# The router's logits from turned float32 rows as stationary quarters, in all chunks of tokens

## What was changed

Steps 0 to 3 of the first two chunks now copy the turned tile once, in float32, into `yt` (ScalarE the even tiles, VectorE the odd ones), where before ScalarE wrote the high part of each and VectorE the low part. Step 4 forms the logits as the last chunk does: for each of 4 tiles and 4 blocks of the model width, 4 quarters of 32 columns of `yt` are stationary and the 16 columns of `wr` move, 64 matmuls in all. The step with the 8 matmuls of 512 columns and the step that turned the result back with 32 small matmuls are gone, with the split router weights; all later steps come one piece earlier.

```diff
@@ -146,8 +146,6 @@
         zeros = alloc(ctx, "zeros", [P, DM], F32)
         noise_sb = alloc(ctx, "noise_sb", [P, TILES, E], F32)
         wr = alloc(ctx, "wr", [P, DC, 2 * E], F32)
-        wr_split = alloc(ctx, "wr_split", [P, DC, 4 * E], F32R)
-        both_halves = alloc(ctx, "both_halves", [4 * E, 2 * E], F32)
         base = alloc(ctx, "base", [P, E], F32)
         more_rounds = alloc(ctx, "more_rounds", [P, 1], I32)

@@ -307,10 +305,6 @@
         yt_ready = sem("yt_ready")
         yt_act = sem("yt_act")
         yt_dve = sem("yt_dve")
-        wr_high = sem("wr_high")
-        wr_ready = sem("wr_ready")
-        lt_ready = sem("lt_ready")
-        lt_act = sem("lt_act")
         logits_ready = sem("logits_ready")
         softplus_ready = sem("softplus_ready")
         gap_ready = sem("gap_ready")
@@ -373,9 +367,7 @@
                 if m < HEADS:
                     prep[f"{use} {m}"] = len(prep)

-        AT_TURNED = TPC
-        AT_LOGITS = TPC + 1
-        YT_LAST = TPC * (CHUNKS - 1)
+        AT_LOGITS = TPC
         AT_SELECT = AT_LOGITS + 1
         AT_GAP = AT_LOGITS + 2
         AT_RANKS = AT_LOGITS + 3
@@ -386,15 +378,6 @@

         FAR = 4096
         assert FAR >= CAP and CT + CAP <= 2 * CT and TPC == DC
-
-        def turned_rows(p, j=None):
-
-            cols = bass.ds(p * CT, CT) if j is None else bass.ds(p * CT + j * P, P)
-            return xt_hi[:, :, cols], xt_lo[:, :, cols]
-
-        def turn_tile(at):
-
-            return psum[:, at].rearrange("p (c t) -> p c t", t=P)

         def row_hi(j):

@@ -1008,35 +991,17 @@

                     pe.wait_ge((y_act, y_dve)[f % 2], LEAD + 2 * p + f // 2 + 1)
                     if f:
-                        pe.wait_ge(yt_dve, TPC * p + f)
+                        pe.wait_ge((yt_dve, yt_act)[f % 2], 2 * p + (f + 1) // 2)
                     turn_rows(f, 7)
-                elif f == AT_TURNED:
-                    turned_logits(p)
                 elif f == AT_LOGITS:
-                    logits_back(p)
+                    wait_apart(pe, pe_passed, slots_ready, LEAD + p)
+                    wait_apart(pe, pe_passed, yt_act, 2 * p + TPC // 2)
+                    wait_apart(pe, pe_passed, yt_dve, 2 * p + TPC // 2)
+                    for j in range(TPC):
+                        last = logits(j, j, 6)
+                    last.then_inc(logits_ready, 1)
                 elif f == AT_RANKS:
                     ranks(p, 6)
-
-            def turned_logits(p):
-
-                pe.wait_ge(wr_ready, 2)
-                pe.wait_ge(yt_dve, TPC * (p + 1))
-                hi, lo = turned_rows(p)
-                for c in range(DC):
-                    mm(psum[0:4 * E, 7], wr_split[:, c], hi[:, c], start=(c == 0), stop=False)
-                    last = mm(psum[0:4 * E, 7], wr_split[:, c], lo[:, c], start=False, stop=(c == DC - 1))
-                last.then_inc(lt_ready, 1)
-
-            def logits_back(p):
-
-                wait_apart(pe, pe_passed, slots_ready, LEAD + p)
-                wait_apart(pe, pe_passed, lt_act, p + 1)
-                for j in range(TPC):
-                    for first in range(0, P, QUAD):
-                        last = mm(psum[first:first + QUAD, 6, j * 2 * E:(j + 1) * 2 * E],
-                                  yt[0:4 * E, 0, j * P + first:j * P + first + QUAD], both_halves[:],
-                                  start=True, stop=True)
-                last.then_inc(logits_ready, 1)

             def ranks(p, at):

@@ -1051,17 +1016,14 @@
                               start=(i == 0), stop=(i == TPC - 1))
                 last.then_inc(rank_ready, 1)

-            def logits(p, j, held, at):
-                if j == 0:
-                    pe.wait_ge(slots_ready, LEAD + p)
-                pe.wait_ge((yt_act, yt_dve)[j % 2], YT_LAST + j // 2 + 1)
+            def logits(j, held, at):
+
                 for c in range(DC):
                     for first in range(0, P, QUAD):
                         last = mm(psum[first:first + QUAD, at, j * 2 * E:(j + 1) * 2 * E],
                                   yt[:, held, c * P + first:c * P + first + QUAD], wr[:, c],
                                   start=(c == 0), stop=(c == DC - 1))
-                if j == TPC - 1:
-                    last.then_inc(logits_ready, 1)
+                return last

             pe.wait_ge(small_in, ALL_IN)

@@ -1083,7 +1045,9 @@
                     pe.wait_ge((y_act, y_dve)[f % 2], LEAD + 2 * p + f // 2 + 1)
                     turn_rows(f, 4 + f)
                 for f in range(TPC):
-                    logits(p, f, f, LAST)
+                    pe.wait_ge((yt_act, yt_dve)[f % 2], 2 * p + f // 2 + 1)
+                    last = logits(f, f, LAST)
+                last.then_inc(logits_ready, 1)
                 pe.wait_ge(sx_in, 2 * DMA)
                 pe.wait_ge(rest_cleared, 1)
                 idle_rows(8, FULL)
@@ -1296,11 +1260,9 @@
             def route(p, f):

                 if f < TPC:
-                    act.wait_ge(yt_ready, TPC * p + f + 1)
-                    copy(turned_rows(p, f)[0], turn_tile(7), ACT.Copy).then_inc(yt_act, 1)
-                elif f == AT_TURNED:
-                    act.wait_ge(lt_ready, p + 1)
-                    copy(yt[0:4 * E, 0], psum[0:4 * E, 7], ACT.Copy).then_inc(lt_act, 1)
+                    if f % 2 == 0:
+                        act.wait_ge(yt_ready, TPC * p + f + 1)
+                        copy(yt[:, f], psum[:, 7], ACT.Copy).then_inc(yt_act, 1)
                 elif f == AT_LOGITS:
                     nc.scalar.preload_act_table_set(EXP_AND_LN)
                     softplus(p, 6)
@@ -1353,9 +1315,6 @@

                 if 0 < f < 3:
                     pair_hi(HEADS - 1, f - 1)
-                elif f == 3:
-                    act.wait_ge(small_in, ALL_IN)
-                    copy(wr_split[:, :, 0:2 * E], wr[:], ACT.Copy).then_inc(wr_high, 1)

             chunk(0, last_pair, True)
             for t in range(1, CHUNKS - 1):
@@ -1628,9 +1587,9 @@

                 at = bass.ds(p * TPC, TPC)
                 if f < TPC:
-                    dve.wait_ge(yt_act, TPC * p + f + 1)
-                    hi, lo = turned_rows(p, f)
-                    dv.tensor_tensor(lo, turn_tile(7), hi.bitcast(F32), ALU.subtract).then_inc(yt_dve, 1)
+                    if f % 2:
+                        dve.wait_ge(yt_ready, TPC * p + f + 1)
+                        dv.tensor_copy(yt[:, f], psum[:, 7]).then_inc(yt_dve, 1)
                 elif f == AT_SELECT:
                     select(p, at, chain, 6)
                 elif f == AT_SLOTS:
@@ -1826,12 +1785,6 @@

                 if f == 0:
                     head_result(HEADS - 1, 1)
-                elif f == 3:
-                    dve.wait_ge(wr_high, 1)
-                    dv.tensor_tensor(both_halves[:], ident[0:4 * E, 0:2 * E], ident[0:4 * E, 2 * E:4 * E], ALU.add)\
-                        .then_inc(wr_ready, 1)
-                    dv.tensor_tensor(wr_split[:, :, 2 * E:4 * E], wr[:], wr_split[:, :, 0:2 * E].bitcast(F32), ALU.subtract)\
-                        .then_inc(wr_ready, 1)

             chunk(0, chain, last_half)
             before_chunks = chain.base + chain.n
```

## The computation

```python
logits = x @ w_gate                      # x 1536 x 512, w_gate 512 x 8
noise_scale = np.log1p(np.exp(x @ w_noise))
noisy_logits = logits + noise_scale * noise
top2 = np.argpartition(-noisy_logits, 2, axis=1)[:, :2]
...
out[mask] += top2_w[mask, k, None] * (h @ w2[e])
```

## The kernel as it stood

| what | before |
|---|---|
| time, median of 3 | 911.89 us (910.85 to 913.51) |
| the profiled execution's own time | 909.75 us |
| its span | 908.0 us |
| TensorE matmul (PE) busy | 886.9 us, 98% |
| VectorE (DVE) busy | 524.9 us, 58% |
| ScalarE (ACT) busy | 431.0 us, 47% |
| PE's share of the chain that ended last | 95% |
| mean granted TensorE clock | 0.996 |
| PE busy, 299 to 398 us | 99.00 of 99.00 us |
| PE busy, 398 to 408 us | 10.00 of 10.00 us |
| PE busy, 553 to 566 us | 10.25 of 13.00 us |

### Its profile

One profiled execution on the slowest core, in us unless ns is written; L12 is line 12 of the kernel. 1 busy time (PEld: TensorE's weight loads), 2 busy tenths in 40 slices (PEclk: granted clock), 3 DMA queues, 4 the chain that ended last, 5 costly groups with the idle time before them and its releaser, 6 DMA issues.

```text
span 908.0 us, 12397 instructions
## 1 busy us (share of the span) xinstructions
PE 886.9 (98%) x4467; PEld 726.4 (80%) x4467; DVE 524.9 (58%) x970; ACT 431.0 (47%) x708; POOL 141.9 (16%) x147
## 2 busy tenths in 40 slices
PE   6999999999999999999999998999999999999996
PEld 4677777777777888878887887988888888888885
DVE  6787887877865544436543656734345443445363
ACT  4667867777677322344233423433434243424360
POOL 2021211221222000000500060510000000005063
PEclk9999999999999999999999999999999999999998
DMA  5133341331642433322532253546252544426464
GB/s 126 36 85 93 99 119 51 117 108 45 191 149 94 138 105 108 112 93 94 198 127 92 93 185 134 186 134 211 91 182 90 186 146 156 167 99 247 160 226 170
DMA packets 84305, 119.03 MB, mean 131 GB/s; under 512 B 19258, under 2 KB 47930, under 8 KB 84256
## 3 DMA queue, kind: packets, MB, share of 16 engines
q1 hardware_dynamic: 79328, 104.08, 35.6%
q0 software_dynamic: 4928, 14.35, 4.5%
HBM read 89.12 MB, written 29.39 MB: 131 GB/s over the span
## 4 chain that ended last, share of the span: by engine, by line
PE 95%; DVE 3%; ACT 1%; issue 1%; POOL 0%; DMA 0%; POOLq 0%; DVEq 0%; SPq 0%; ACTq 0%
PE psum L846 13%; PE psum L930 11%; PE psum L931 11%; PE psum L932 11%; PE psum L946 10%; PE psum L947 10%; PE psum L945 10%; PE psum L811 4%; PE psum L831 4%; PE psum L832 4%; PE psum L788 2%; PE psum L943 2%; PE psum L942 2%; PE psum L1127 1%; PE psum L800 1%; DVE neg_max L1505 1%
## 5 line engine op out<-in xcount | busy, mean ns | idle before, releaser
L846 PE MATMUL psum<-probs,vx 128*128 128x386 f32 x384 | 155.6, 487 | 0.1
L945 PE MATMUL psum<-down_hi,hid_hi 128*128 128x512 f32 x384 | 150.9, 393 | 0.0
L946 PE MATMUL psum<-down_lo,hid_hi 128*128 128x512 f32 x384 | 149.9, 390 | 0.0
L947 PE MATMUL psum<-down_hi,hid_lo 128*128 128x512 f32 x384 | 149.9, 390 | 0.0
L1194 ACT ACTIVATE probs<-psum 128x384 f32<-128x384 f32 x192 | 90.3, 489 | 62.8 <-PE psum L832 60.6
L1378 ACT ACTIVATE hid_hi<-psum 128x448 fp32r<-128x448 f32 x64 | 34.8, 543 | 173.5 <-PE psum L932 173.5
L1505 DVE TENSOR_REDUCE neg_max<-psum 128x1 f32<-128x768 f32 x96 | 91.3, 955 | 26.4 <-PE psum L811 22.6
L1874 DVE SCALAR_TENSOR_TENSOR hid_lo<-psum,hid_hi 128x384 fp32r<-128x384 f32 x64 | 35.6, 557 | 110.5 <-ACT hid_hi L1378 110.5
L1540 DVE TENSOR_TENSOR up_lo<-raw,up_hi 128x1024 fp32r<-128x1024 f32 x56 | 68.5, 1224 | 53.3 <-ACT down_hi L1229 53.2
L831 PE MATMUL psum<-qa,ka 102*128 102x384 f32 x192 | 93.5, 487 | 0.8 <-DVEq L1518 0.7
L931 PE MATMUL psum<-sx_lo,up_hi 128*128 128x448 f32 x256 | 93.6, 366 | 0.0
(11 more groups left out here) (230 smaller groups left out, 1538.9 us busy)
## 6 DMA issues: line engine op xcount, KB each, us to landing
raw<-in_moe_w SPq DMA_DIRECT2D x64, 512.0 KB, 4.3
raw<-in_moe_w_in SPq DMA_DIRECT2D x24, 512.0 KB, 3.4
raw<-in_moe_w_out SPq DMA_DIRECT2D x24, 512.0 KB, 5.1
slot_x<-zeros SPq DMA_DIRECT2D x7, 1024.0 KB, 5.6
slot_rows<-slot_x SPq DMA_DIRECT2D x8, 768.0 KB, 6.6
raw_q<-in_q SPq DMA_DIRECT2D x30, 192.0 KB, 3.3
raw_k<-in_k SPq DMA_DIRECT2D x30, 192.0 KB, 3.7
slot_y<-y_sb SPq DMA_DIRECT2D x7, 768.0 KB, 3.6
```

The source lines that it names most:

```text
L846: mm(psum[:, 5 + half, 0:WIDE], vx[:, n % 2, c], probs[:, at % SLOTS], start=(c == 0), stop=(c == J - 1)).then_inc(unit_done, 1)
L945: mm(dst, hid_hi[:, held, cols], down_hi[:, slot, f % GP], start=(f == 0), stop=False)
L946: mm(dst, hid_hi[:, held, cols], down_lo[:, slot, f % GP], start=False, stop=False)
L947: return mm(dst, hid_lo[:, held, cols], down_hi[:, slot, f % GP], start=False, stop=(f == pieces - 1))
```

## Measured

New time over old: 0.998, so close to no change.

| | before | after |
|---|---|---|
| median time, 20 runs each | 912.21 us (907.83 to 913.75) | 909.71 us (907.77 to 912.6) |
| span of the profiled execution | 908.0 us | 908.4 us |
| first turn of routed rows to the last chunk's turns | 181.14 us | 179.02 us |

The ratio is 0.998, with a 95% interval of 0.997 to 0.9989: 1.0 to 2.7 us less. The forecast was 909.8 us.

The account below looks back on a forecast made before the run. TensorE was taken to bound the kernel where the change acts, its matmuls following without a gap. Removing 4.8 us and adding 2.7 us gave about 2.1 us less: 909.8 us, range 907.8 to 911.6 us.

Parts of the forecast that it names:

- What was removed: TensorE, each routed chunk: eight matmuls of 512 columns, 1.83 us, and the turn back, about 0.57 us; together 2.40, twice 4.8 us.
- What was added: TensorE, each routed chunk: 64 quarter matmuls as in the last chunk, 1.23 us, taken as 1.35 us, twice 2.7 us.
- an allowance for changing over: Around the new step on TensorE: perhaps 0.1 to 0.2 us to empty and refill the row of matmuls.
- the sum of 2.1 us less: Whole kernel: 4.8 us removed less 2.7 us added, about 2.1 us less, 0.23%.
- Off the path: ScalarE and VectorE: halved copies and one router step less gain nothing, both engines being idle for much of these stretches.
- The way to the other side: TensorE's weight loads: 128 records wait 1.4 us per chunk for issue, step 2.75 us instead of 2.40, end near 912.6 us.

## Looking back

### Why the prediction was right

**Main cause.** The kernel became faster because TensorE, which had no gap between its matmuls in this part, got a shorter router step in each of two chunks. Before, a chunk's logits took eight matmuls of 512 columns (1.83 us) and a step that turned the result back (0.57 us), 2.40 us together; after, 64 matmuls with stationary quarters of 32 columns take 1.41 us. Twice the difference is 1.98 us. Between two fixed points of the program around both chunks the profiled executions went from 181.14 to 179.02 us, 2.12 us less, and the medians of 20 runs from 912.21 to 909.71 us, with a ratio of 0.998 (0.997 to 0.9989). The 0.14 us between 1.98 and 2.12 are not accounted for; three kernels with the same TensorE steps differed by 0.06 us in this distance.

**What was removed** was taken as 2.40 us per chunk, read as distances between starts. That held: with the eight matmuls done twice the same stretch grew by 3.66 us, which is exactly 2 x 1.83, and with half of them left out it fell by 1.86.

**What was added** was taken as 1.35 us per chunk, from the last chunk, which did the same work before the change (1.23 us and an allowance for changing over). It measured 1.41 us, 0.06 more: the starts take 1.20 us, and 0.2 us lie on the two sides. So the sum of 2.1 us less should have been 1.98, and that the stretch shows 2.12 after all is the unexplained 0.14 us, not the sum's merit.

**Off the path.** The prediction gave nothing to the lighter copies on ScalarE and VectorE and nothing to the later router steps coming a piece earlier. Both were tried. The baseline is the stretch between the two fixed points in the kernel after, 179.02 us. With the old copies done beside the new ones the stretch was 179.07 us, and with the logits and all later steps put back a piece 179.08 us.

**The way to the other side** was that TensorE's weight loads would wait for the issue of so many small instructions: 0.7 us had been seen for 64 small records, and at that rate 128 records would wait 1.4 us per chunk. The step in the reasoning that does not hold is the rate. The wait comes once per step, ahead of its first small load, and was 0.35 us with 32 records and 0.35 us with 128; the matmuls did not stand still for it.

**What a longer burst does** was not forecast. With the 64 matmuls done twice in one step (256 records), TensorE stopped for 2.36 us in the first chunk after 184 records, with no semaphore to wait for, and then ran at a granted clock of about 0.50 for some 3 us; the kernel took 1.0052 of before, where the work alone would have made it level. Done twice one step later it stopped after 159. The change's burst of 128 records ended before that. The cause of the stop is open, and with it how near 128 records are to it.

**Size and noise.** A gain of 2.1 us in 912 is 0.23%, and the medians' interval says 0.11 to 0.30%: the kernel became faster, but the size is known only to about 1 us from the times alone. That the median of 909.71 us lies 0.1 us from the forecast of 909.8 is luck in part, since the base itself moved from 911.89 us (3 runs, on which the forecast stood) to 912.21 us (20 runs). The spans of the two profiled executions show the gain with the wrong sign (908.0 and 908.4 us), since the execution after reached the first routed chunk 3.50 us later.

### What to carry to other kernels

Where TensorE runs without a gap, price a small step by the distance between the starts of the large matmuls on its two sides, and take the new step from a place in the same kernel that already does it. With a narrow moving side (16 columns here), try the wide operand stationary in quarters and take the quarters in turn: with the two loops in the other order the step of 1.41 us took 1.45 us more, and with whole tiles it took 3.59 us. Before relying on an issue wait that grows with the number of instructions, look where it lies: here it came once per step. Keep such a burst short: 128 small records in the first pass of TensorE's loop over the chunks ran through, while 256 did not, and the same work split over two steps cost 3.1 us less than in one.

### What the runs showed of the hardware that was not expected

- A quarter of the array at a time and the four in turn, 128 float32 records start 9.4 ns apart; the same records with the same quarter four times in a row start 20.7 ns apart, 64 records of 64 columns 30.8 ns, 32 records of 128 columns 109 ns. Fewer and wider matmuls were slower each time than the quarters taken in turn.
- A burst of 256 small records stopped for 2.2 to 2.4 us in the first pass of the loop over the chunks, after 159 or 184 of them, with no semaphore to wait for, whether the DMA queues were 99.7% busy or nearly idle. In the second pass the same 256 ran through in 2.34 us. The cause is not shown.
- The granted clock fell to 0.50 (1.2 GHz) about 2 to 4 us after TensorE had stopped, for some 3 us, so that a stop of 2.36 us cost nearly 4: of the 6.03 us that the doubled sets added, 2 x 1.05 us were work.
- From one execution to another the time to the first routed chunk varied between 374.23 and 377.62 us in kernels that have the same instructions ahead of it, which is more than the change's whole gain. The distance between two fixed instructions differed by 0.06 us over three kernels with the same TensorE steps.
- The weight loads' wait for issue at a row of small matmuls was 0.35 us, once, with 32 records and with 128.
